# Second mixture of experts: down products half a block behind the projections, result tiles kept in PSUM, another ELU, token sums on GpSimd

### Which function is being tuned?

```python
# q, k, v: batch 2, heads 8, seq 576, head_dim 64
out_d = sm_attn(q_d, k_d, v_d)             # over means of 4 tokens
out_up = np.repeat(out_d, factor, axis=2)
mask = np.abs(pos[:, None] - pos[None, :]) < factor
...
return (out_up + out_local).astype(np.float32)

# x: 1152 x 512, w_in: 512 x 2048, w_out: 2048 x 512
h = x @ w_in
g = np.where(h > 0.0, h, alpha * (np.exp(np.minimum(h, 0.0)) - 1.0))
return (g @ w_out).astype(np.float32)

# w1: 4 x 512 x 1024, w2: 4 x 1024 x 512
p = domain_probs / (domain_probs.sum(-1, keepdims=True) + 1e-09)
for e in range(E):
    h = np.maximum(x @ w1[e], 0.0)
    out += p[:, e:e + 1] * (h @ w2[e])
```

### What was edited?

The down products of a half are cut in two parts: tiles 0 to 3, which come after the second step of their half, and tiles 4 to 8, which come after the first step of the next half. The order on TensorE is step, down part, step, down part. Step 0 now takes tokens 0 to 511 (256 a quadrant) and step 1 tokens 512 to 1151 (320 a quadrant), so that tiles fit the steps. The last additions of a step write their result into a PSUM bank, where ScalarE and VectorE read it. ELU is computed as max(exp(-relu(-h)) - 1, h) in one operation, in the PSUM bank; before it was two operations with a tile in SBUF. A bank of an up group is thus free only when its low part is written (`h_lo_ready`), before it was free after the first of the two. The token sums of batch 0 move from VectorE, between the groups of a block, to GpSimd. Weight splits of the mixture are ordered by first use and waited for in parts; the high parts of `wb` are written during the second step, before during the first. The high parts of the first weights of the mixture come one group later, and the split of the token sums of batch 1 is interleaved with the first step.

```diff
@@ -54,11 +54,14 @@
 
 
 QF = FB // 2
-N2 = HALF
+STEP_TOKENS = ((0, 256), (512, 320))
+STEP_SUMS = (0, 256)
+DOWN2_TILES = (range(0, 4), range(4, MT))
+N2 = 320
 PAIRS2 = FC // 2
 HALVES = EXPERTS * HALVES2
 TILES_STEP = 4 * PAIRS2
-S1, S2, S4 = range(3)
+S2, S1, S4 = range(3)
@@ -164,10 +167,20 @@
 
         def t_raw(b, t):
 
-            return h_spare[:, T_RAW[t], b * SEQ:(b + 1) * SEQ].rearrange("p (k n) -> p k n", k=2)
+            t0, n = STEP_TOKENS[b]
+            return h_spare[:, T_RAW[t], t0:t0 + 2 * n].rearrange("p (k n) -> p k n", k=2)
+
+        def t_cols(b):
+            return slice(STEP_SUMS[b], STEP_SUMS[b] + STEP_TOKENS[b][1])
 
         def y_quad(b, kh, th):
-            return y_acc[:, 2 * kh:2 * kh + 2, b * SEQ + N2 * th:b * SEQ + N2 * (th + 1)]
+            t0, n = STEP_TOKENS[b]
+            return y_acc[:, 2 * kh:2 * kh + 2, t0 + n * th:t0 + n * (th + 1)]
+
+        def y_chunk(b, n):
+
+            t0, width = STEP_TOKENS[b]
+            return slice(None), n if n < 2 else n - 2, slice(t0, t0 + 2 * width)
 
@@ -418,21 +431,26 @@
                     last = nc.tensor.matmul(bank_cols, w_lo(n), x_hi_(n), start=False, stop=(n == chunks - 1))
                 last.then_inc(done, 1)
 
-            def up(n, t0, width, f, bank):
-
-                pe.wait_ge(moe_free, n + 1)
-                product(psum[:, bank, 0:width],
-                        lambda k: wa_hi[:, k, 128 * f:128 * (f + 1)], lambda k: wa_lo[:, k, 128 * f:128 * (f + 1)],
-                        lambda k: x_hi[:, k, t0:t0 + width], lambda k: x_lo[:, k, t0:t0 + width], KC, group_done)
+            def bank_free1(w, g):
+
+                if g < 4:
+                    pe.wait_ge(y_added, T1 * KC * w + g + 1)
+                elif g < 12:
+                    pe.wait_ge(h_lo_ready, UP1 * w + g - 3)
+                else:
+                    pe.wait_ge(y_added, Y_CREDIT + T1 * KC * w + g - 11)
 
...
                 def tokens(kh, th):
-                    at = (slice(None), slice(2 * kh, 2 * kh + 2), slice(b * SEQ + N2 * th, b * SEQ + N2 * (th + 1)))
+                    at = (slice(None), slice(2 * kh, 2 * kh + 2), slice(t0 + width * th, t0 + width * (th + 1)))
...
+                pe.wait_ge(h_lo_ready, UPS_LAYER1 + TILES_STEP * v)
                 pe.wait_ge(y_lo_ready, Y_PARTS * b + 2)
-                for p in range(PAIRS2):
-                    pe.wait_ge(h_lo_ready, UPS_LAYER1 + TILES_STEP * (v - 1) + p + 1)
+                pe.wait_ge(wa_lo_ready, KC * w + 2)
+                for p in range(PAIRS2):
                     product2(bank(BANK_A, p), weights(0, 0, p), tokens(0, 0), True, False, p1_done)
                 pe.wait_ge(y_lo_ready, Y_PARTS * b + 3)
-                for p in range(PAIRS2):
-                    pe.wait_ge(moe_free, MOE_CREDIT + GROUPS_LAYER1)
-                    pe.wait_ge(c21_ready, PAIRS2 * v + p + 1)
+                pe.wait_ge(s_lo_ready, 3 * j + 1)
+                for p in range(PAIRS2):
+                    if p == 1:
+                        pe.wait_ge(y_added, Y_CREDIT + T1 * KC * BLOCKS1 * BATCH)
                     product2(bank(BANK_B, p), weight_sum(S2, p), token_sum(T2_), True, False, p6_done)
                 pe.wait_ge(y_lo_ready, Y_PARTS * b + 6)
+                pe.wait_ge(wa_lo_ready, KC * (w + 1))
                 for p in range(PAIRS2):
...
                     product2(bank(BANK_A, p), weights(0, 1, p), tokens(1, 0), False, True, p2_done)
-                for p in range(PAIRS2):
-                    pe.wait_ge(c12_ready, PAIRS2 * v + p + 1)
+                pe.wait_ge(s_lo_ready, 3 * j + 2)
+                for p in range(PAIRS2):
                     product2(bank(BANK_C, p), weight_sum(S1, p), token_sum(T1_), True, False, p5_done)
                 for p in range(PAIRS2):
...
                     product2(bank(BANK_B, p), weights(1, 0, p), tokens(0, 1), False, False, p7_done)
+                pe.wait_ge(s_lo_ready, 3 * j + 3)
                 for p in range(PAIRS2):
                     pe.wait_ge(w_ready, PAIRS2 * v + p + 1)
...
 
-            def block2(e, half):
+            def down2(e, half, part):
 
                 j = 2 * e + half
-                w = 2 * BLOCKS1 + j
-                pe.wait_ge(wa_lo_ready, KC * (w + 1))
-                pe.wait_ge(s_lo_ready, 3 * (j + 1))
-                for b in range(BATCH):
-                    step2(j, b)
-                pe.wait_ge(wb_lo_ready, FC * (w + 1))
-                for m in range(MT):
-
-                    b = 0 if 128 * (m + 1) <= SEQ else 1
-                    pe.wait_ge(h_lo_ready, UPS_LAYER1 + TILES_STEP * (2 * j + b + 1))
+                pe.wait_ge(wb_lo_ready, FC * (2 * BLOCKS1 + j + 1))
+                pe.wait_ge(h_lo_ready, UPS_LAYER1 + TILES_STEP * (2 * j + part + 1))
+                for m in DOWN2_TILES[part]:
                     pe.wait_ge(down2_free, MT * j + m + 1)
                     product(psum[:, DOWN2_BANKS[(MT * half + m) % 2], :],
                             lambda f: h_hi[:, f, 128 * m:128 * (m + 1)], lambda f: h_lo[:, f, 128 * m:128 * (m + 1)],
                             lambda f: wb_hi[:, f, :], lambda f: wb_lo[:, f, :], FC, down2_done)
+
+            def expert2(e, last):
+
+                step2(2 * e, 1)
+                down2(e, 0, 0)
+                step2(2 * e + 1, 0)
+                down2(e, 0, 1)
+                step2(2 * e + 1, 1)
+                down2(e, 1, 0)
+                if not last:
+                    step2(2 * e + 2, 0)
+                down2(e, 1, 1)
 
 
             pe.wait_ge(zeros_set, 1)
...
                 for g in range(GROUPS1):
                     group1(w, 1, g)
 
-            with pe.Fori(0, EXPERTS) as e:
-                block2(e, 0)
-                block2(e, 1)
+            step2(0, 0)
+            with pe.Fori(0, EXPERTS - 1) as e:
+                expert2(e, False)
+            expert2(EXPERTS - 1, True)
 
...
 
...
             def elu_hi(w, b, g):
                 t0 = b * SEQ + N1 * (g // FC)
                 act.wait_ge(elu_ready, UP1 * w + g + 1)
-                nc.scalar.copy(h_hi[:, g % FC, t0:t0 + N1], elu_sum[:, g % 2, :]).then_inc(h_hi_ready, 1)
+                nc.scalar.copy(h_hi[:, g % FC, t0:t0 + N1], psum[:, MOE_BANKS[g % 4], 0:N1]).then_inc(h_hi_ready, 1)
...
             def split_w2(j, n):
 
-                if n < KC:
+                if n in (0, 1, 3, 4):
+                    c = n if n < 2 else n - 1
                     act.wait_ge(s_raw_ready, 4 * j + 3)
-                    nc.scalar.copy(wa_hi[:, n, :], wa_raw[:, n, :]).then_inc(wa_hi_ready, 1)
+                    nc.scalar.copy(wa_hi[:, c, :], wa_raw[:, c, :]).then_inc(wa_hi_ready, 1)
                 else:
-                    act.wait_ge(s_raw_ready, 4 * j + 4)
-                    nc.scalar.copy(s_hi[:, n - KC], s_raw[:, n - KC]).then_inc(s_hi_ready, 1)
-
-            def step2(j, b):
+                    q = {2: S2, 5: S1, 6: S4}[n]
+                    act.wait_ge(s_raw_ready, 4 * j + 4 if q == S4 else 4 * j + 3)
+                    nc.scalar.copy(s_hi[:, q], s_raw[:, q]).then_inc(s_hi_ready, 1)
...
                 for p in range(PAIRS2):
                     act.wait_ge(p1_done, PAIRS2 * v + p + 1)
-                    act.wait_ge(h_lo_ready, UPS_LAYER1 + TILES_STEP * (v - 1) + 3 * PAIRS2 + p + 1)
-                    nc.scalar.copy(p1_sum[:, p], psum[:, BANK_A[p], 0:N2]).then_inc(p1_copied, 1)
-                if b == 0:
+                    act.wait_ge(c21_ready, PAIRS2 * v + p + 1)
+                    nc.scalar.copy(p1_sum[:, p, 0:width], psum[:, BANK_A[p], 0:width]).then_inc(p1_copied, 1)
+                if border:
+                    for n in range(3):
+                        split_y(1, n)
+                if b == 1:
                     split_wb(w, 0)
                     split_wb(w, 1)
                 for p in range(PAIRS2):
                     act.wait_ge(p2_done, PAIRS2 * v + p + 1)
-                    hidden_hi(0, 0, p, psum[:, BANK_A[p], 0:N2])
-                if b == 0:
+                    hidden_hi(0, 0, p, BANK_A)
+                if border:
+                    split_y(1, 3)
+                    split_y(1, 4)
+                if b == 1:
                     split_wb(w, 2)
                 for p in range(PAIRS2):
                     act.wait_ge(c22_ready, PAIRS2 * v + p + 1)
-                    hidden_hi(1, 1, p, w_sum[:, p])
-                if b == 0:
+                    hidden_hi(1, 1, p, BANK_A)
+                if border:
+                    split_y(1, 5)
+                    split_y(1, 6)
+                if b == 1:
                     split_wb(w, 3)
                 for p in range(PAIRS2):
-                    act.wait_ge(c12_ready, UNIT_CREDIT + PAIRS2 * v + p + 1)
-                    hidden_hi(0, 1, p, u2_sum[:, p])
+                    act.wait_ge(c12_ready, PAIRS2 * v + p + 1)
...
+
+            def next_weights2(j):
+
+                act.wait_ge(p4_done, PAIRS2 * (2 * j + 2))
```

(185 more changed lines are left out.)

107 lines of the change are left out of this document (50 added, 57 removed).

### What did one profiled run look like?

One profiled execution on the slowest core, in us unless ns is written; L12 is line 12 of the kernel. 1 busy time (PEld: TensorE's weight loads), 2 busy tenths in 40 slices (PEclk: granted clock), 3 DMA queues, 4 the chain that ended last, 5 costly groups with the idle time before them and its releaser, 6 DMA issues.

```text
span 711.6 us, 13259 instructions
## 1 busy us (share of the span) xinstructions
PE 674.4 (95%) x4756; PEld 615.4 (86%) x4756; DVE 409.2 (58%) x778; ACT 282.3 (40%) x759; POOL 316.6 (44%) x263
## 2 busy tenths in 40 slices
PE   7989999999999899888998999989989989989998
PEld 4669999999999799877898898888888988988996
DVE  4475666767687674777257266275374383572552
ACT  3474656556467364443134034043133132330310
POOL 5465444545369535874433353264054234334200
PEclk9798999999999999999999999999999999999999
DMA  9733151614111221201101110111011011010002
GB/s 201 184 80 93 60 133 61 175 34 128 59 60 60 84 94 59 84 36 60 59 6 55 60 49 10 59 59 40 19 59 59 0 59 59 0 59 0 0 31 101
DMA packets 51484, 46.04 MB, mean 65 GB/s; under 512 B 31616, under 2 KB 33920, under 8 KB 51456
## 3 DMA queue, kind: packets, MB, share of 16 engines
q1 hardware_dynamic: 51456, 45.67, 21.3%
HBM read 43.30 MB, written 2.36 MB: 64 GB/s over the span
## 4 chain that ended last, share of the span: by engine, by line
PE 76%; DVE 12%; issue 3%; ACT 3%; SPq 2%; POOL 1%; DMA 1%; DVEq 0%; ACTq 0%; POOLq 0%
PE psum L416 16%; PE psum L417 15%; PE psum L418 15%; PE psum L488 8%; PE psum L492 7%; PE psum L490 7%; DVE h_lo L925 4%; DVE h_lo L896 3%; DVE sums L884 1%; PE psum L408 1%; DVE sums L890 1%; DMA q_in<-in_q 1%; PE psum L334 1%; PE psum L362 1%; SPq L251 1%
## 5 line engine op out<-in xcount | busy, mean ns | idle before, releaser
L1086 POOL TENSOR_TENSOR wb_lo<-wb_raw,wb_hi 128x512 fp32r<-128x512 f32 x64 | 86.1, 1359 | 179.7 <-ACT wb_hi L658 179.6
L965 DVE SCALAR_TENSOR_TENSOR o_acc<-psum,gate_now,o_acc 128x512 f32<-128x512 f32 x72 | 54.0, 750 | 134.9 <-PE psum L418 134.9
L1086 POOL TENSOR_TENSOR wa_lo<-wa_raw,wa_hi 128x512 fp32r<-128x512 f32 x60 | 77.5, 1321 | 95.8 <-ACT wa_hi L702 76.0
L417 PE MATMUL psum<-wb_lo,h_hi 128*128 128x512 f32 x288 | 112.1, 389 | 0.0
L418 PE MATMUL psum<-wb_hi,h_lo 128*128 128x512 f32 x288 | 112.1, 389 | 0.0
L416 PE MATMUL psum<-wb_hi,h_hi 128*128 128x512 f32 x288 | 112.1, 389 | 0.0
L416 PE MATMUL psum<-h_hi,wb_hi 128*128 128x288 f32 x256 | 77.9, 304 | 5.5 <-DVE h_lo L896 3.7
L719 ACT COPY sums<-psum 128x288 f32<-128x288 f32 x32 | 12.6, 399 | 170.0 <-PE psum L492 147.7
L488 PE MATMUL psum<-x_hi,wa_hi 128*128 128x288 f32 x192 | 59.5, 310 | 18.4 <-ACT sums L719 18.4
L417 PE MATMUL psum<-h_lo,wb_hi 128*128 128x288 f32 x256 | 76.0, 297 | 0.0
L418 PE MATMUL psum<-h_hi,wb_lo 128*128 128x288 f32 x256 | 75.8, 296 | 0.0
(11 more groups left out here) (137 smaller groups left out, 1639.4 us busy)
## 6 DMA issues: line engine op xcount, KB each, us to landing
wa_raw<-in_moe_w_in SPq DMA_DIRECT2D x8, 1024.0 KB, 5.4
wb_raw<-in_moe_w_out SPq DMA_DIRECT2D x8, 1024.0 KB, 5.0
wa_raw<-in_moe_w SPq DMA_DIRECT2D x8, 1024.0 KB, 4.9
wb_raw<-in_moe_w SPq DMA_DIRECT2D x8, 1024.0 KB, 5.0
out<-o_acc SPq DMA_DIRECT2D x9, 256.0 KB, 2.0
q_in<-in_q SPq DMA_DIRECT2D x12, 144.0 KB, 3.7
k_in<-in_k SPq DMA_DIRECT2D x12, 144.0 KB, 3.8
v_in<-in_v SPq DMA_DIRECT2D x6, 288.0 KB
```

The source lines that it names most:

```text
L417: nc.tensor.matmul(bank_cols, w_hi(n), x_lo_(n), start=False, stop=False)
L965: nc.vector.scalar_tensor_tensor(o_acc[:, m, :], psum[:, DOWN2_BANKS[(MT * half + m) % 2], :], gate_now[:, m:m + 1], o_acc[:, m, :], ALU.m ...
L1086: nc.gpsimd.tensor_tensor(lo[:, c, :], raw[:, c, :], hi[:, c, :].bitcast(F32), ALU.subtract).then_inc(lo_ready, 1)
```

### What were the times without the change?

| what | value |
|---|---|
| time, median of 3 runs | 711.89 us (711.64 to 714.14) |
| profiled execution: its own time, its span | 713.66 us, 711.6 us |
| TensorE busy (PE) | 674.4 us, 95% of the span |
| VectorE (DVE), ScalarE (ACT), GpSimd (POOL) busy | 409.2, 282.3, 316.6 us |
| mean granted TensorE clock | 0.974 |
| chain that ended last, by engine | PE 76%, DVE 12%, issue 3%, ACT 3% |

### What did the forecast say?

The prediction took TensorE to set the pace, with VectorE and ScalarE having room. Its terms summed as 711.9 - 17.5 - 8 + 4 = 690.4 us; it predicted 690 us, between 681 and 701.

### Did it help?

The edit saved 5.0% of the run time.

The changed kernel takes 678.03 us (median of 4 runs, 675.39 to 679.51) against 713.01 us of the kernel before, run beside it. The ratio is 0.950, with a 95% interval of 0.946 to 0.955.

What follows compares the result with a forecast made beforehand.

Steps and rivals of the forecast that it cites:

- Down products behind each step hide the tail: Between a half's two steps: down products run beside VectorE's last result tiles, returning about 2.5 us a half.
- sources in PSUM shorten the tail: At the end of a step: reading result tiles from PSUM should also shorten VectorE's 4.06 us for three; no separate size.
- Seven halves at 49.3 us: In the mixture: one half takes 49.3 us, and seven of eight halves give 7 x 2.5 = 17.5 us.
- 8 us for the ELU layer and the border: Around the border between the layers: finer waits and the move to GpSimd return an estimated 8 us, clock included.
- The wait in the ELU layer put down to the first token sums: First of four 10 us slices: TensorE idle 3.5 us at clock 0.83, where VectorE does the first token sums.
- 4 us off for held banks and late weights: ELU banks held until the low part, weights split within 11 to 12 us of use: 4 us lost.
- Widths of 256 and 320 cost nothing: In the mixture's steps: widths of 256 and 320 columns sum to two of 288, so no change.

### Why was the prediction wrong in its range and in its main reason?

The prediction was 690 us, between 681 and 701; measured were 678.0. It gave 17.5 us to down products placed behind each step, 8 us to the start and end of the ELU layer and to the border between it and the mixture, and took 4 us off for new waits. The mixture runs in eight halves of 512 hidden units, each of two steps and its down products.

**The main cause.** In the kernel before, GpSimd computed the next weight sums just where VectorE finished the first step of a half. Beside it, VectorE's operations with both inputs in SBUF took 1.2 to 1.7 us instead of 0.45, and TensorE waited. The change ends this in two ways: GpSimd's sums are moved, and the tiles are read from PSUM. With the new GpSimd timing alone in the kernel before, time fell from 711.0 to 687.4 us, and three low parts at the step's end took 1.19 us instead of 4.06. With tiles in PSUM but the old timing and the old order of down products, the kernel took 676.8 us, as fast as the changed one. In the last half of the kernel before, where GpSimd has no sums to make, the same three low parts took 1.18 us. This agrees with the Trainium skill, page "SBUF — State Buffer", section "Who interferes with whom": a VectorE instruction with two SBUF inputs contends with a GpSimd instruction that reads SBUF, and one with at most one SBUF input, outside the modes that use two ports, does not.

- **Down products behind each step hide the tail: the step that failed as a reason.** Its size came out nearly right by luck: whatever closes the gap between the two steps of a half gives the forecast 2.5 us (49.32 - 46.82 = 2.50). But with the down products put back in one piece the kernel took 677.2 us, the same. The tail that they should hide was long only because of GpSimd. The reading stopped at the chain of waits (TensorE for ScalarE, ScalarE for VectorE) and took 4.06 us for three tiles as their price, though the same operation takes 0.45 us elsewhere. That sources in PSUM shorten the tail was forecast too, and held. Whether the new order alone would have hidden the long tail was not tried: with the old timing, high parts of `wb` would be written while a down part still reads them. The product at 529.60 us, taken for the fourth of the next step, is its third; the 2.5 us hold.
- **Seven halves at 49.3 us: the gaps, but not the clock.** From the first down tile of the mixture to the last, time fell by 19.4 us. Six of the seven gaps lie there, 6 x 2.50 = 15.0 us; that of the first half comes before its down tiles, in the border. The other 4.4 us are three halves of the kernel before that took 50.8 us instead of 49.3, at a granted clock of 0.97 instead of 1.00. The prediction had read only a stretch with short halves and put this at nothing. With the new GpSimd timing alone every half ran at 1.00 and this stretch took 352.0 us, so the 4.4 us too came without the other parts. In such a half, right after the idle gap, slices of 2 us show a granted clock down to 0.50. Why this followed the gap in three halves and not in the other three is open.
- **8 us for the ELU layer and the border: too small.** They gave 6.9 + 6.6 = 13.5 us, new waits already taken off. Against that stand 8 - 4 = 4 us and the 2.5 us of the first half's gap, 6.5 us together. This is the term most mis-sized. With the new GpSimd timing alone, 4.2 of the border's 6.6 us came.
- **The wait in the ELU layer put down to the first token sums: wrong.** VectorE made those from 210.8 to 215.7 us. TensorE's wait ended at 236.17 us, for a low part, and the operations ahead of it were the slow kind, while GpSimd split tokens and weights (timeline of the kernel before):

```profile
228.56 1.68 DVE L896 TENSOR_TENSOR h_lo<-sums,h_hi 128x288 fp32r<-128x288 f32 x1
231.62 1.54 DVE L896 TENSOR_TENSOR h_lo<-sums,h_hi 128x288 fp32r<-128x288 f32 x1
234.52 1.52 DVE L896 TENSOR_TENSOR h_lo<-sums,h_hi 128x288 fp32r<-128x288 f32 x1
...
236.17 0.60 PE L416 MATMUL psum<-h_hi,wb_hi 128*128 128x288 f32 x1 [3.45 <-DVE h_lo L896]
```

- With the old ELU (two operations, result in SBUF) put back into the changed kernel and the token sums left on GpSimd, 3.0 us of the ELU layer and 2.6 us of the border came back (683.1 us in all). The other 3.9 us of the ELU layer lie with the moved sums, the later first weights or both, or in part in the scatter of about 2 us between traces; these were not run apart.
- **4 us off for held banks and late weights: too much.** In the trace of the changed kernel TensorE waits 1.1 us for a held bank, once, and nowhere in the steady halves for a weight.
- **Widths of 256 and 320 cost nothing: right.** A half took 46.82 us with them and 46.88 us with 288 and the new timing.

So against 17.5 + 8 - 4 = 21.5 us forecast, the traces show 32.9 without the attention: 4.4 more in the mixture, from the clock, and 13.5 in the ELU layer and the border where 6.5 were put. The medians differ by 35.0 us, with an interval of 32 to 39 us.

### What carries over to other kernels?

When a VectorE operation on the critical path takes two or three times its usual duration in some places, look first at what GpSimd does at that moment, before the path is rearranged. Either of two cheap remedies did the mixture's whole job here: move GpSimd's work to a stretch where VectorE isn't waited for, or leave one operand of VectorE's operation in PSUM. The time lost is more than the gap itself where the granted clock falls behind it, and a period read in one stretch may not hold in the others. A large change can win for a small reason; taking its parts back one at a time, and also all together, finds it.

### What did the runs show that was not expected?

- Contention lengthens both sides: beside VectorE's two-input operations GpSimd's four sums took 1.37 to 1.51 us each and without them 1.29.
- A tiny VectorE copy of `gate_now` within SBUF took 0.16 us for 5 columns in the changed kernel while GpSimd was idle, and 1.27 us for 4 columns while GpSimd wrote low parts, though it has a single input. It did not make TensorE wait.
- In the changed kernel, removing the result tiles from PSUM cost nothing in the steady halves, but 7.9 us in the border of the layers (34.6 against 26.7), the one place where tokens, weights and a step's tail meet. With the down products in one piece and a wait for each bank, the same removal cost 3.8 us (29.7 against 25.9).
- The attention, with the same code in all eight kernels, varied by 5.4 us between profiled executions. That is more than several effects studied here, so they were read by stretches.
